# An mLSTM block and two gated feed-forward layers: loads reordered, one tile moved, and work passed from GpSimd to VectorE and ScalarE

### Which function is being tuned?

```python
# _attn_ref: B, H, S, D = 2, 8, 768, 40; for every t
m_new = np.maximum(f_gate[:, :, t] + m, i_gate[:, :, t])
f_stab, i_stab = np.exp(f_gate[:, :, t] + m - m_new), np.exp(i_gate[:, :, t] - m_new)
C = f_stab * C + i_stab * outer(vt, kt);  n = f_stab * n + i_stab * kt
y[:, :, t] = sigmoid(o_gate[:, :, t]) * (C @ qt) / np.maximum(np.abs(n @ qt), 1.0)
# _moe_ref: x is y as (1536, 320)
xn = x / np.sqrt(np.mean(x * x, axis=-1, keepdims=True) + 1e-06) * rms_g
x = silu(xn @ w_gate) * (xn @ w_val) @ w_out
# _moe2_ref
return sigmoid(x @ w_gate2) * (x @ w_val2) @ w_out2
```

### What does the change do?

The issue order of the loads changes: the output gate of tile 0 goes ahead of the later gate rows, the first weights go behind the loads of tile 1, and in the loop the weights of the next unit stand ahead of the log rows, the wait for `keep_logs(2)` and the inputs of the next tile. Tile 4 moves from unit 6 to 8, tile 5 from 9 to 11, tile 6 from 12 to 13; the last part of the gate rows is prepared one unit earlier or sooner, and its columns are taken in unit 5 in place of 4. The constants come in three pieces. VectorE takes over the causal bar and the first spread of tile 1 from GpSimd. The norm's gain is no longer multiplied on rows by GpSimd (`yg` is gone) but on columns, as the scale of the rounding of x; the rounding and its rest are three instructions each in place of one, and `turn_x` has four matmuls in place of three.

```diff
-COLS_UNIT = 4
+COLS_UNIT = 5
-SCORE_AT = {1: 2, 3: 3, 6: 4, 9: 5, 12: 6, 15: 7, 18: 8, 21: 9, 24: 10, 27: 11}
+SCORE_AT = {1: 2, 3: 3, 8: 4, 11: 5, 13: 6, 15: 7, 18: 8, 21: 9, 24: 10, 27: 11}
-TURN_AT = {u + (3 if u < 12 else 2): t for u, t in SCORE_AT.items()}
+TURN_AT = {u + (3 if u < 14 else 2): t for u, t in SCORE_AT.items()}
-PREP_AT = dict(zip([0, 1, 2, 3, 4, 7, 9, 11, 13, 15], range(2, NF)))
+PREP_AT = dict(zip([0, 1, 2, 3, 4, 7, 9, 10, 12, 14], range(2, NF)))
...
@@ sync: loads
             load_v(0)
+            load_gate(0)
             sp.dma_start(fi_row[:, :, 1:CH], fi_in[:, :, 1:CH]).then_inc(gates_rest, 16)
-            load_gate(0)
-            load_gv(0)
             load_v(1)
             load_gate(1)
+            load_gv(0)
             load_wo(0)
+            load_gv(1)
             load_k(0)
             load_k(1)
-            load_gv(1)
             load_wo(1)
+            sp.dma_start(banned, const[:, C_BAN:C_END]).then_inc(ban_in, 16)
...
+            load_gate(2)
             load_qk(3)
-            load_logs(3)
-            load_gate(2)
             for u in range(0, PART1 + 1):
-                if u == 2:
-                    keep_logs(2)
-                if u in OWN_AT:
-                    t = OWN_AT[u]
-                    if t + 2 < NT:
-                        load_logs(t + 2)
                 gv, out = weight_steps(u + 1)
                 for n in gv:
                     load_gv(n)
                 for n in out:
                     load_wo(n)
                 if u == 0:
+                    load_logs(3)
                     load_v(3)
                     load_k(3)
+                    load_gate(3)
                     load_qk(4)
-                    load_gate(3)
-                if u in OWN_AT:
-                    t = OWN_AT[u]
-                    if t + 3 < NT:
-                        load_qk(t + 3)
+                if u == 2:
+                    keep_logs(2)
+                if u - 1 in OWN_AT:
+                    t = OWN_AT[u - 1]
                     if t + 2 < NT:
+                        load_logs(t + 2)
                         load_v(t + 2)
                         load_k(t + 2)
                         load_gate(t + 2)
+                    if t + 3 < NT:
+                        load_qk(t + 3)
...
@@ gpsimd: first_spread(1), ban_logs, gain_y and gain_tail go; less_m(2), keep_logs(2) from unit 1 to before unit 0
@@ scalar
             def round_x(t):
                 act.wait_ge(xt_done, t + 1)
-                nc.scalar.activation(x_hi[:, :, bass.ts(t, P)],
-                                     xt_ps(t)[:, 0:3 * P].rearrange("p (m s) -> p m s", m=3),
-                                     ACT.Copy).then_inc(xhi_done, 1)
+                if t == 0:
+                    act.wait_ge(gains_in, 16)
+                for m in range(3):
+                    ins = nc.scalar.activation(x_hi[:, m, bass.ts(t, P)], xt_ps(t)[:, P * m:P * m + P], ACT.Copy,
+                                               scale=gain_col[:, m:m + 1])
+                ins.then_inc(xhi_done, 1)
@@ vector
+            def ban_logs(t):
+                dve.wait_ge(logs_in[t % 2], 16 * (t // 2))
+                if t == B:
+                    dve.wait_ge(ban_in, 16)
+                nc.vector.tensor_tensor(logs[t % 2][:], logs[t % 2][:], banned.unsqueeze(1).broadcast_to([P, H, L]),
+                                        ALU.add).then_inc(logs_banned, 1)
...
             first_spread(0, 1)
+            first_spread(1, 0)
+            first_spread(1, 1)
...
             weight_rows(1)
+            stabiliser(2)
             rest_x(1)
             decays(1)
             rest_gv(1)
+            ban_logs(2)
             for u in range(UNITS):
...
                 if u == 0:
                     update_state(0)
                     update_state(1)
-                    stabiliser(2)
-                if u == 2:
+                if u == 1:
                     sum_logs(2)
...
+                if u in SCORE_AT and SCORE_AT[u] + 1 < NT:
+                    ban_logs(SCORE_AT[u] + 1)
@@ tensor: turn_x
-                for m in range(3):
-                    mm = pe.matmul(xt_ps(t)[:, P * m:P * m + P], yg[:, P * m:P * m + P], by_root[:], start=True, stop=True)
+                for m in range(2):
+                    pe.matmul(xt_ps(t)[:, P * m:P * m + P], y[t % 2][:, P * m:P * m + P], by_root[:], start=True, stop=True)
+                for i in range(2):
+                    mm = pe.matmul(xt_ps(t)[R * i:R * i + R, 2 * P:3 * P], y[t % 2][:, 2 * P:DM], by_root[:], start=True,
+                                   stop=True)
```

More of the change, by code:

```diff
@@ L50 @@
 TANH_UNITS = ENDS[1]
-SCORE_AT = {1: 2, 3: 3, 6: 4, 9: 5, 12: 6, 15: 7, 18: 8, 21: 9, 24: 10, 27: 11}
+SCORE_AT = {1: 2, 3: 3, 8: 4, 11: 5, 13: 6, 15: 7, 18: 8, 21: 9, 24: 10, 27: 11}
 OWN_AT = {u + 1: t for u, t in SCORE_AT.items()}
-TURN_AT = {u + (3 if u < 12 else 2): t for u, t in SCORE_AT.items()}
+TURN_AT = {u + (3 if u < 14 else 2): t for u, t in SCORE_AT.items()}
 EXP_AT = {u - 1: t for u, t in SCORE_AT.items()}
 BEFORE_COLS = B + sum(u < COLS_UNIT for u in TURN_AT)
-PREP_AT = dict(zip([0, 1, 2, 3, 4, 7, 9, 11, 13, 15], range(2, NF)))
-C_IDENT, C_TAIL, C_A, C_LOG = 0, P, P + 1, P + 2
-C_SEL = P + 3
-C_BAN = C_SEL + B * H
+PREP_AT = dict(zip([0, 1, 2, 3, 4, 7, 9, 10, 12, 14], range(2, NF)))
+C_TAIL, C_A, C_LOG, C_SEL = 0, 1, 2, 3
+C_IDENT = C_SEL + B * H
+C_BAN = C_IDENT + P
 C_END = C_BAN + L
@@ L154, in build @@
             fill = sba("fill", [P, TB], BF16)
-            gain_row = sba("gain_row", [P, DM])
+            gain_col = sba("gain_col", [P, 3])
             half_pow = sba("half_pow", [P, 1])
@@ L176, in build @@
             ssq, rstd = (sba(n, [P, 1]) for n in ("ssq", "rstd"))
-            yg = sba("yg", [P, 3 * P])
             by_root = sba("by_root", [P, P])
@@ L196, in build @@
         cols_ps = lambda p: (tail_bank[:, 0], y_bank[:, 1], tail_bank[:, 1])[p]
-        gates_in, gates_rest, consts_in, masks_in, gains_in = (
-            sem(n) for n in ("gates_in", "gates_rest", "consts_in", "masks_in", "gains_in"))
+        gates_in, gates_rest, consts_in, ident_in, ban_in, masks_in, gains_in = (
+            sem(n) for n in ("gates_in", "gates_rest", "consts_in", "ident_in", "ban_in", "masks_in", "gains_in"))
         qk_in = [sem(f"qk_in{n}") for n in range(3)]
@@ L214, in build @@
                              "log_lo_done", "a_hi_done", "a_lo_done", "w_done"))
-        lhs_const, rhs_const, rhs_first, setup_pool, im_done, exps_done, cols_turned, cols_done, diag_done, rhs_own, rhs_pool = (
+        lhs_const, rhs_const, rhs_first, setup_pool, im_done, exps_done, cols_turned, cols_done, diag_done, rhs_own = (
             sem(n) for n in ("lhs_const", "rhs_const", "rhs_first", "setup_pool", "im_done", "exps_done",
-                             "cols_turned", "cols_done", "diag_done", "rhs_own", "rhs_pool"))
+                             "cols_turned", "cols_done", "diag_done", "rhs_own"))
         bank_done = [sem(f"bank_done{m}") for m in range(2)]
@@ L222, in build @@
         vw_done, decayed, st_done, state_done = (sem(n) for n in ("vw_done", "decayed", "st_done", "state_done"))
-        gate_done, den_done, rden_done, y1_done, y_done, ssq_done, rstd_done, yg_done, root_done = (
+        gate_done, den_done, rden_done, y1_done, y_done, ssq_done, rstd_done, root_done = (
             sem(n) for n in ("gate_done", "den_done", "rden_done", "y1_done", "y_done", "ssq_done", "rstd_done",
-                             "yg_done", "root_done"))
+                             "root_done"))
         xt_done, xhi_done, xlo_done = sem("xt_done"), sem("xhi_done"), sem("xlo_done")
@@ L381, in less_log @@
                                         ALU.subtract).then_inc(a_done, 1)
[L383 to L409, removed]
             def weigh_v(t):
@@ L449, in _ @@
             pool.wait_ge(rhs_const, 1)
-            first_spread(1)
             less_m(1)
             keep_logs(1)
-            gain_y(0)
             root(0)
-            gain_tail(0)
             less_log(1)
-            gain_y(1)
             root(1)
-            gain_tail(1)
             weigh_v(0)
             rest_wo(0)
-            ban_logs(2)
             weigh_v(1)
             rest_wo(1)
+            less_m(2)
+            keep_logs(2)
             for u in range(LAST_BLOCK):
                 if u in OWN_AT:
-                    gain_y(OWN_AT[u])
                     root(OWN_AT[u])
-                    gain_tail(OWN_AT[u])
                 if u in SCORE_AT:
@@ L474, in _ @@
                         weigh_v(t)
-                    if t + 1 < NT:
-                        ban_logs(t + 1)
                 for n in weight_steps(u)[1]:
                     rest_wo(n)
-                if u == 1:
-                    less_m(2)
-                    keep_logs(2)
                 if u == 2:
@@ L487, in _ @@
         def _(act):
-            act.dma_start(consts[:], const).then_inc(consts_in, 16)
```

(32 more changed lines are left out.)

### What did one profiled run look like?

How to read it: one execution, slowest core, us unless ns; L and a number is a source line. 1 busy time by engine, 2 the same in 40 slices (tenths; PEclk the granted TensorE clock), 3 DMA queues, 4 the chain that set the end, 5 groups by cost and what they waited for, 6 DMA issues and landing times.

```text
span 503.1 us, 7904 instructions
## 1 busy us (share of the span) xinstructions
PE 469.2 (93%) x3077; PEld 390.5 (78%) x3079; DVE 234.7 (47%) x426; ACT 185.7 (37%) x409; POOL 84.3 (17%) x111
## 2 busy tenths in 40 slices
PE   6876669889999899999999999999999999999996
PEld 4666568788887688888888888888888888888884
DVE  6588446757755645453654555222232222322222
ACT  3464224644542624423644456222132221321222
POOL 5487422635241220100000000000000000000000
PEclk8799559899999999999999999999999999999999
DMA  7471822434212121000123320000010000100001
GB/s 220 149 231 48 274 78 88 153 113 154 78 52 76 40 68 54 1 1 0 59 89 99 124 78 0 1 0 0 1 53 1 0 1 0 52 2 0 1 0 52
DMA packets 16228, 31.32 MB, mean 62 GB/s; under 512 B 1968, under 2 KB 9856, under 8 KB 16192
## 3 DMA queue, kind: packets, MB, share of 16 engines
q1 hardware_dynamic: 15824, 30.42, 19.0%
q10 hardware_dynamic: 368, 0.40, 0.4%
HBM read 28.81 MB, written 2.01 MB: 61 GB/s over the span
## 4 chain that ended last, share of the span: by engine, by line
PE 72%; issue 13%; POOL 5%; DVE 4%; DMA 3%; ACT 2%; SPq 0%; POOLq 0%; DVEq 0%; ACTq 0%
PE gv_bank L1110 44%; PE y_bank L1161 5%; PE y_bank L1162 5%; PE y_bank L1163 5%; PE tail_bank L1170 3%; PE tail_bank L1169 3%; POOL logs L395 1%; DMA qk_sb<-qk 1%; DMA gv_raw<-wgv 1%; PE att_bank L1046 1%; PE tail_bank L1098 1%; POOL wo_split L439 1%; PE att_bank L1057 1%; POOL yg L404 1%; POOL rstd L431 1%
## 5 line engine op out<-in xcount | busy, mean ns | idle before, releaser
L1110 PE MATMUL gv_bank<-x_hi,gv_split 128*128 128x512 f32 (+1 forms) x790 | 245.4, 379 | 11.0 <-DVE hid L867 8.5
L1110 PEld LDWEIGHTS gv_bank<-x_hi,gv_split 128*128 128x128 f32 x790 | 147.1, 192 | 39.1 <-issue 9.0
L1110 PE MATMUL gv_bank<-x_lo,gv_split 128*128 128x512 f32 (+1 forms) x474 | 176.1, 374 | 0.0
L575 ACT ACTIVATE hid_hi<-hid 128x512 fp32r<-128x512 f32 (+1 forms) x79 | 47.1, 596 | 156.2 <-DVE hid L880 90.5
L1110 PEld LDWEIGHTS gv_bank<-x_lo,gv_split 128*128 128x128 f32 x474 | 91.1, 192 | 14.7
L880 DVE TENSOR_TENSOR hid<-hid,gv_bank 128x512 f32<-128x512 f32 x48 | 33.0, 687 | 131.4 <-PE gv_bank L1110 131.4
L887 DVE TENSOR_TENSOR hid_lo<-hid,hid_hi 128x512 fp32r<-128x512 f32 (+1 forms) x79 | 59.7, 756 | 46.4 <-ACT hid_hi L575 46.4
L568 ACT ACTIVATE hid<-gv_bank 128x512 f32<-128x512 f32 (+1 forms) x79 | 43.8, 555 | 96.0 <-PE gv_bank L1110 95.8
L1161 PE MATMUL y_bank<-hid_hi,wo_split 128*128 128x512 f32 (+1 forms) x158 | 59.4, 376 | 1.9 <-DVE x_lo L900 1.5
L1163 PE MATMUL y_bank<-hid_hi,wo_split 128*128 128x512 f32 (+1 forms) x158 | 59.0, 374 | 1.0 <-issue 1.0
L1162 PE MATMUL y_bank<-hid_lo,wo_split 128*128 128x512 f32 (+1 forms) x158 | 59.0, 373 | 0.0
(11 more groups left out here) (145 smaller groups left out, 393.9 us busy)
## 6 DMA issues: line engine op xcount, KB each, us to landing
gv_raw<-wgv SPq DMA_DIRECT2D x24, 384.0 KB, 3.2
logs<-log_store SPq DMA_DIRECT2D x10, 512.0 KB, 3.7
qk_sb<-qk SPq DMA_DIRECT2D x24, 160.0 KB
wo_raw<-wo SPq DMA_DIRECT2D x24, 160.0 KB, 3.1
v_sb<-v SPq DMA_DIRECT2D x12, 168.0 KB, 4.1
gate<-og SPq DMA_DIRECT2D x12, 160.0 KB, 2.3
k_sb<-k SPq DMA_DIRECT2D x10, 160.0 KB, 5.5
outT<-y_out SPq DMA_DIRECT2D x6, 256.0 KB, 2.0
```

The lines of the kernel that those rows point to most:

```text
L575: nc.scalar.activation(hid_hi[j][:, 0:size], hid[j][:, 0:size], ACT.Copy).then_inc(hi_done, 1)
L1110: mm = pe.matmul(ps[:, 0:size], lhs, rhs, start=(i == 0), stop=(i == len(passes) - 1))
```

### How fast was the old version?

| what | value |
|---|---|
| time, median of 3 runs | 507.85 us (506.64 to 509.77) |
| the profiled execution's own time | 504.91 us |
| its span | 503.1 us |
| TensorE busy | 469.2 us (93%) |
| VectorE / ScalarE / GpSimd busy | 234.7 / 185.7 / 84.3 us |
| TensorE busy in 0 to 120 us | 93.0 us |
| TensorE busy in 160 to 503 us | 336.5 of 343 us |
| `logs` with the bar, GpSimd | 10 instructions, mean 2394 ns |
| `yg`, GpSimd (320 columns) | 12 instructions, mean 898 ns |
| mean granted TensorE clock | 0.963 |

### What did the forecast say?

TensorE is busy nearly without a break after about 120 us, so only the head could gain: waits 11.9, clock 6.5, gain wait 1.0, together 19.4 us, less 7 given back, leave 12: 507.85 - 12 = 496 us, range 489 to 504.

### Did it help?

Faster: a run takes 0.66% less time than it did.

The kernel after takes 503.93 us (median of 20 runs, 500.99 to 508.83) against 507.03 us (20 runs, 504.07 to 509.77) for the kernel before: ratio 0.9934, with a 95% interval of 0.9909 to 0.9958. That is 3 us faster, a quarter of the 12 us forecast.

A forecast was written before the change was run, and what follows sets the result against it.

The forecast's parts named there:

- these 11.9 us follow from one queue: 45 to 80 us: three TensorE waits (3.2, 4.4, 4.3 us) come from weight loads queued behind the log rows' wait; all could go.
- The clock's refund of 6 to 7 us: 45 to 80 us: some 15 us of matmuls ran at half clock and would take 6 to 7 us less at full.
- the move of tile 4: Moving tile 4 out of 45 to 80 us, counted within the up to 18.4 us that can go; no size of its own.
- Ten bars of 1.22 us: VectorE's added bars: about 12 us, three or four where VectorE is nearly the limit, most of the rest beside busy TensorE.
- The strongest way to the other side: Units 0 to 16: VectorE limits, bars hold TensorE 12 us, clock falls, half the waits go: about 511 us; no separate chance.

### Why the prediction named the right place and four times the gain

The prediction was 12 us faster (496 us); the kernel became 3 us faster (503.93 against 507.03, ratio 0.9934). Direction and place were right, the cause of the waits was not.

**The main cause.** Around the first threaded tiles (units 3 to 5) TensorE is held by the order of ScalarE's instructions, which the change leaves as it was: the sum of squares of a finished tile stands ahead of the next unit's activation and waits for the tile's norm on VectorE. In the trace of after the gate products of unit 3 ended at 44.1 us and their activation ran at 49.3, and TensorE stood 3.0 us for the gating, as it had 3.2 before. When in the kernel after that sum of squares and the scaled identity were moved behind the next unit's activation, and GpSimd's root with them, the ratio to the kernel before went from 0.9934 to 0.9831 (0.9792 to 0.9870). That is 5.2 us, or some 3 to 7 by the two intervals, of the 8.9 us that were forecast and did not come. The rest is not traced to one thing; the clock, below, is part of it.

**The step that failed: "these 11.9 us follow from one queue", so that all of them could go.** The prediction read ScalarE's idle time of 6.39 us before the weights as the cause of three TensorE waits. It was one cause of one of them. The first wait (3.2 us) ended at 50.1 us, before that load was issued at 51.7: in the trace of before the activation ran at 48.5 us behind the same sum of squares (for which ScalarE had idled 3.17 us), and VectorE's gating at 49.6 behind a scan of the log gates. The order itself was not changed in the kernel before, so its share there is read from the trace and not measured. With the load order of after put alone into the kernel before, ScalarE no longer waited for weights and the 4.4 us wait went, yet the other two were 6.1 and 4.7 us: 10.8 us stayed of 11.9, and the kernel took 504.98 us against 506.68. With the loads earlier TensorE came 1.7 us earlier to the gating, and waited there longer.

**The wait at the columns was swapped.** Before, TensorE stood 4.4 us for the exponentials of the last gate rows and 4.3 us for the columns. The change takes the columns a unit later; by then they must wait for the rest of x of tile 2, which stands on ScalarE behind tile 3's sum of squares: one wait of 5.1 us. With the columns in another bank and so free of it the kernel took 502.86 us (ratio 0.9909, 0.9874 to 0.9943), a gain over after that the intervals do not resolve; the waits for gating grew from 7.5 to 10.8 us.

**The clock's refund of 6 to 7 us did not come.** The estimate behind it, that some 15 us of matmuls ran at half clock in 45 to 80 us, was right for the kernel before (TensorE was busy 15.2 us of 49.5 to 74 us, where the clock was 0.50), and in that stretch the clock did rise, from 0.66 to 0.89 and 0.83. But half clock appeared in 20 to 45 us, where the clock was 1.00 before and 0.73 after. Counted in slices of 0.5 us over 0 to 142 us, half clock lasted 37.5 us before and 30.7 after, but TensorE was busy in 28.1 and 29.9 us of it: before, 9 us of the half clock lay in waits and cost nothing. With fillers in the gaps of the head the clock of 20 to 45 us was 0.93, and the kernel was not measurably faster (503.58 us, ratio 0.9921). In the two traces the first gate products begin at 26.5 us before and at 21.3 after, but that is where the half clock fell: two kernels with the same start as after began them at 26.0 and 27.2 us, with half clock ahead of them. How much of the missing gain is the clock's is open, for it differs from run to run: the runs of after go from 500.99 us at a mean clock of 0.978 to 507.25 at 0.964.

**Where the 3 us come from.** Moving tiles 4 to 6 to later units, with the columns and the weights that go with them, is needed for the gain: with these back in place and all else kept, the kernel took 508.68 us (ratio 1.0009, 0.9971 to 1.0047). The prediction named the move of tile 4, but only as a part of a larger sum. The load order alone, put into the kernel before, gained too (ratio 0.9946), so the parts do not simply add up, and what the others cost is not measured.

**The bars on VectorE cost what was priced, and it had no effect that can be measured.** Ten bars of 1.22 us were priced at 12 us of VectorE's time, and they took 12.2. VectorE's busy time rose by 5.0 us only, because other instructions got shorter: the rest of the hidden columns fell from 59.7 to 51.2 us in all. With the bar alone back on GpSimd the ratio was 0.9939, beside 0.9934. The strongest way to the other side (511 us, each bar holding TensorE) did not happen. A cost that the sum of the prediction leaves out is that of the three-piece rounding and rest of x: TensorE's wait for the rest of x ahead of unit 0 went from 1.3 to 2.0 us, and the one ahead of unit 7 from 1.2 to 1.9.

### What carries over to other kernels?

When an in-order engine is idle before one instruction, look at what stands behind it: work that another engine needs may have been ready for microseconds, and moving the waiting instruction behind it can pay more than making another input come sooner. A wait is worth its length only if the next chain is not almost as late; remove it alone in thought, and read when each other input of the instruction was ready. A refund of the clock is not added to a sum unless the trace shows what will keep TensorE busy ahead of it, and half clock inside a wait is not a cost to be refunded. Where a stretch of one trace is compared with that of another, see first where the half clock fell in each.

### What did the runs show of the hardware that was not expected?

**The clock stayed at half through a busy stretch.** In the kernel before it was 0.50 from about 50 to 74 us, although TensorE was busy for 7.58 of the first 8 us; two waits of 4.4 and 4.3 us followed, with 3.81 busy us in 62 to 66. A stretch of the kernel before:

```profile
50.00:58.00 8.00, 7.58 (x96) 6.86 (x96) 2.34 (x3) 1.08 (x3) 4.50 (x4) 0.50 0.67 212
```

**A VectorE instruction beside one of GpSimd took seven times as long.** The kernel before, unit 8 (timeline of both engines; the same instruction on VectorE took 0.42 us elsewhere):

```profile
93.01 3.00 DVE L887 TENSOR_TENSOR hid_lo<-hid,hid_hi 128x256 fp32r<-128x256 f32 x1 [0.48 <-ACT hid_hi L575]
```

```profile
93.34 2.38 POOL L395 TENSOR_TENSOR logs<-logs,consts 128x1024 f32<-128x1024 f32 x1
```

The longest of this group is 0.83 us in after, where the bar is VectorE's own. The Trainium skill, "SBUF — State Buffer", section "SBUF: two separate sides", says that a VectorE instruction with two SBUF inputs and a GpSimd instruction that reads SBUF take a shared pair of ports in turn, each for a whole instruction. The trace agrees: VectorE's instruction began at 93.01 us, when GpSimd was still in the instruction ahead of the bar (0.75 us from 92.64), and ended 0.3 us behind the bar. TensorE did not wait behind it: it had no wait between 92.1 and 108.6 us. With the bar back on GpSimd in the kernel after the longest of this group was 1.34 us, and that kernel was not measurably slower.
